# A fused attention and two-MLP kernel: tau awaited later, one more parts buffer, v of block 0 transposed by TensorE, weight casts on ScalarE, the last block's ends reordered

**Profile.** How to read it: one execution, slowest core, us unless ns; L and a number is a source line. 1 busy time by engine, 2 the same in 40 slices (tenths; PEclk the granted TensorE clock), 3 DMA queues, 4 the chain that set the end, 5 groups by cost and what they waited for, 6 DMA issues and landing times.

```text
span 1179.6 us, 14401 instructions
## 1 busy us (share of the span) xinstructions
PE 1160.5 (98%) x5270; PEld 972.2 (82%) x5270; DVE 581.0 (49%) x854; ACT 490.3 (42%) x802; POOL 46.3 (4%) x40
## 2 busy tenths in 40 slices
PE   7999999999999999999999999999999999999998
PEld 6877788888888888888888888888888888888998
DVE  6967535535535534544543543553553553553443
ACT  6764434433433533433433443442443443343342
POOL 0128200000000000000000000000000000000000
PEclk8999999999999999999999999999999999999999
DMA  8840001001000000000000000100100100000000
GB/s 304 316 138 19 1 1 36 1 1 36 0 0 24 11 0 18 18 0 18 18 0 16 20 0 0 36 0 0 36 0 0 31 0 0 18 1 1 19 1 14
DMA packets 59257, 33.90 MB, mean 29 GB/s; under 512 B 50528, under 2 KB 54368, under 8 KB 59232
## 3 DMA queue, kind: packets, MB, share of 16 engines
q1 hardware_dynamic: 58512, 32.38, 9.0%
q10 hardware_dynamic: 720, 1.18, 0.3%
HBM read 27.39 MB, written 6.16 MB: 28 GB/s over the span
## 4 chain that ended last, share of the span: by engine, by line
PE 93%; DVE 3%; ACT 2%; DMA 1%; issue 1%; ACTq 0%; DVEq 0%
PE ps L883 53%; PE pair L917 20%; PE y L917 16%; PE ps L774 2%; DVE act_full L698 1%; DMA tau_t<-in_tau 1%; PE ps L780 1%; PE ps L782 1%; DVE act_lo L687 1%; ACT act_hi L506 1%; PE y L861 0%; ACT wout_hi L475 0%; PE pair L861 0%; DVE val_hi L671 0%; DVE gate_hi L671 0%
## 5 line engine op out<-in xcount | busy, mean ns | idle before, releaser
L506 ACT ACTIVATE act_hi<-act_full 128x512 fp32r<-128x512 f32 (+1 forms) x336 | 209.4, 623 | 370.1 <-DVE act_full L707 207.4
L687 DVE TENSOR_TENSOR act_lo<-act_full,act_hi 128x512 fp32r<-128x512 f32 (+1 forms) x336 | 233.5, 695 | 233.2 <-ACT act_hi L506 233.2
L707 DVE TENSOR_TENSOR act_full<-factor,ps 128x512 f32<-128x512 f32 (+1 forms) x144 | 97.4, 676 | 228.0 <-PE ps L883 227.8
L698 DVE SCALAR_TENSOR_TENSOR act_full<-factor,ps 128x512 f32<-128x512 f32 (+1 forms) x192 | 129.3, 673 | 103.9 <-ACT factor L492 102.8
L492 ACT ACTIVATE factor<-ps 128x512 f32<-128x512 f32 (+1 forms) x192 | 112.9, 588 | 133.9 <-PE ps L883 133.9
L917 PE MATMUL pair<-act_hi,mid_hi 128*128 128x512 f32 (+1 forms) x384 | 148.9, 388 | 3.6 <-DVE act_lo L687 3.5
L917 PE MATMUL pair<-act_hi,mid_lo 128*128 128x512 f32 (+1 forms) x384 | 148.2, 386 | 0.0
L883 PE MATMUL ps<-vt_hi,eff_hi 128*128 128x512 f32 (+1 forms) x384 | 147.9, 385 | 0.0
L883 PE MATMUL ps<-vt_hi,eff_lo 128*128 128x512 f32 (+1 forms) x384 | 147.7, 385 | 0.0
L917 PE MATMUL pair<-act_lo,mid_hi 128*128 128x512 f32 (+1 forms) x384 | 146.2, 386 | 0.0
L883 PE MATMUL ps<-vt_lo,eff_hi 128*128 128x512 f32 (+1 forms) x384 | 145.9, 385 | 0.0
(11 more groups left out here) (107 smaller groups left out, 1308.4 us busy)
## 6 DMA issues: line engine op xcount, KB each, us to landing
v_nat<-in_v SPq DMA_DIRECT2D x44, 128.0 KB, 2.5
out<-y_nat SPq DMA_DIRECT2D x44, 128.0 KB, 2.1
k_raw<-in_k SPq DMA_DIRECT2D x10, 512.0 KB, 6.8
q_raw<-in_q SPq DMA_DIRECT2D x9, 512.0 KB, 7.5
win_raw<-in_moe_w_in SPq DMA_DIRECT2D x8, 256.0 KB, 7.8
mid_raw<-in_moe_w_out SPq DMA_DIRECT2D x4, 512.0 KB, 8.2
gate_raw<-in_moe_w_gate SPq DMA_DIRECT2D x2, 768.0 KB, 4.9
val_raw<-in_moe_w_val SPq DMA_DIRECT2D x2, 768.0 KB, 4.9
```

The source lines that it names most:

```text
L506: nc.scalar.activation(act_hi[:, slot, 0:w], act_full[t % 2][:, 0:w], ACT.Copy)\
L687: nc.vector.tensor_tensor(act_lo[:, slot, 0:w], act_full[t % 2][:, 0:w], act_hi[:, slot, 0:w].bitcast(F32), ALU.subtract)\
L698: nc.vector.scalar_tensor_tensor(act_full[t % 2][:, 0:w], factor[:, 0:w], 1.0, H[bank_of(b)][:, 0:w], ALU.min, ALU.mult)\
L707: nc.vector.tensor_tensor(act_full[t % 2][:, 0:w], factor[:, 0:w], H[bank_of(b + 1)][:, 0:w], ALU.mult)\
```

**Timings so far.**

| | before |
|---|---|
| time, median of 3 | 1180.9 us |
| profiled execution: its own time, its span | 1181.39 us, 1179.6 us |
| PE (TensorE matmul) busy | 1160.5 us, 98% |
| DVE (VectorE) busy | 581.0 us, 49% |
| ACT (ScalarE) busy | 490.3 us, 42% |
| POOL (GpSimd) busy | 46.3 us, 4% |
| mean granted TensorE clock | 0.996 |

**Reference program.**

```python
qn = q / (norm(q, axis=1) + 1e-06)          # q, k, v: 1 x 6016 x 256, float32
kn = k / (norm(k, axis=1) + 1e-06)
s = kn.transpose(0, 2, 1) @ qn / tau        # 256 x 256, channels against channels
a = softmax(s, axis=-1)
x = (v @ a).reshape(6016, 256)
h = x @ moe_w_in                            # 256 x 2048
x = (h * clip(h + 3, 0, 6) / 6) @ moe_w_out # 2048 x 256
g, val = x @ moe2_w_gate, x @ moe2_w_val    # 256 x 1536 each
out = (g * sigmoid(g) * val) @ moe2_w_out   # 1536 x 256
```

**Patch.**

- `tau` is awaited after the last chunk and no longer after the first; the q loads of chunks 2 and 3 move from ScalarE's queue to SyncE's; the loads and casts of `w_in` start two chunks later.
- `parts` has four buffers instead of three. Filler matmuls on `ones` follow each of the first four chunks (3, 3, 4, 3) instead of the first two (3, 3), and ten instead of eight precede them.
- The last two chunks have 4 and 2 tokens instead of 2 and 4. The sum of squares is reduced inside the last chunk to two rows, which two accumulating matmuls add up (`chan_sums` is gone).
- v of block 0 is loaded in whole rows and transposed by TensorE into two PSUM banks, in place of two fillers and one; ScalarE and VectorE cut it from PSUM behind `eff` products 4 and 5.
- The casts of gate and val in block 0 leave VectorE (four of 1536 columns) for ScalarE (twelve of 512, spread over tiles 1 and 3 to 12), and GpSimd follows piece by piece.
- In the last block the two final products of either MLP are reordered so that half 0 of the output ends five matmuls before half 1, its consumers start on it, and two of the four last stores are issued by ScalarE.

```diff
-    FINAL = [2, CH]
+    FINAL = [CH, 2]
...
-    PARTS = 3
+    PARTS = 4
...
-    WARM = 8
+    WARM = 10
+    FILLERS = (3, 3, 4, 3)
+    BY_ACT = 2
+    WIN_FROM = 2
...
-                if c >= RAWS:
+                if c >= BY_ACT:
...
-                piece = c - len(FIRST)
-                if 0 <= piece < IN_PIECES:
+                for piece in win_pieces.get(c, ()):
...
-            load_v(v_b[0])
+            for s in range(BLOCK // P):
+                sp.dma_start(v_rows[:, s, :], v_b[0][P * s:P * (s + 1), :]).then_inc(v_loaded, 16)
...
-            store(BLOCKS - 1, out_short)
+            store(BLOCKS - 1, out_short, GROUPS // 2)
...
-            pool.wait_ge(chunk_cut, CHUNKS)
+            pool.wait_ge(q_diag_ready, CT)
...
-                    pool.wait_ge(gv_hi_ready, CT * n + t + 1)
-                    lo_pieces(flat(raw), flat(hi), flat(lo), t * half, half)
+            for n in range(2 * half):
+                pool.wait_ge(gv_hi_ready, n + 1)
...
+                elif w in (4, 5):
+                    opening_vt(w - 4)
...
+            def gate_val_piece(n):
+                half = F2 * CT // PIECE
+                hi, raw, loaded = ((gate_hi, gate_raw, gate_loaded) if n < half else
+                                   (val_hi, val_raw, val_loaded))
+                act.wait_ge(loaded, 16 * CT)
+                cols = slice(PIECE * (n % half), PIECE * (n % half + 1))
+                nc.scalar.activation(flat(hi)[:, cols], flat(raw)[:, cols], ACT.Copy)\
+                    .then_inc(gv_hi_ready, 1)
+            opening_casts = {0: [(mid_rows, 2)], 2: [(mid_rows, 3)]}
+            for n, t in enumerate((1, 3, 4, 5, 6, 7, 8, 9, 10, 11, 11, 12)):
+                opening_casts.setdefault(t, []).append((gate_val_piece, n))
+            opening_casts[FT1 - AHEAD - 1].append((wout_rows, 0))
...
-                    if opening and t in (0, 1):
-                        mid_rows(2 + t)
-                    elif opening and t in (7, 8, 9):
-                        wout_rows(t - 7)
+                    if opening:
+                        for cast, n in opening_casts.get(t, ()):
+                            cast(n)
...
+                    if last and m == 0:
+                        act.wait_ge(x2_half_done, 1)
+                    else:
+                        act.wait_ge(down_done, i * TILES + FT1)
                     nc.scalar.activation(x2_hi[:, m, 0:w], X2[m][:, 0:w], ACT.Copy)\
                         .then_inc(x2_hi_ready, 1)
...
+                    if opening and j in (0, 2):
+                        wout_rows(1 + j // 2)
...
+            act.wait_ge(y_t_ready, BLOCKS)
+            for g in range(GROUPS // 2, GROUPS):
+                act.dma_start(out_short[:, GC * g:GC * (g + 1)].rearrange("(s p) c -> p s c", p=SQ),
...
-                total = square if c == CHUNKS - 1 else sums
-                nc.vector.tensor_tensor(total[:, 0:n, :], sums[:, 0:n, :], square[:, 0:n, :],
-                                        ALU.add).then_inc(sums_updated, 1)
+                if c < CHUNKS - 1:
+                    out = total if c == CHUNKS - 2 else sums
+                    nc.vector.tensor_tensor(out[:, 0:n, :], sums[:, 0:n, :], square[:, 0:n, :],
+                                            ALU.add).then_inc(sums_updated, 1)
+                else:
+                    nc.vector.tensor_tensor(total[:, 0:2, :], total[:, 0:2, :], total[:, 2:4, :],
+                                            ALU.add).then_inc(sums_halved, 1)
+                    dve.wait_ge(sums_halved, 1)
+                    dve.wait_ge(squared, c + 1)
+                    nc.vector.tensor_tensor(total[:, 0:2, :], total[:, 0:2, :], square[:, 0:2, :],
+                                            ALU.add).then_inc(totals_ready, 1)
...
-                if c == 0:
-                    dve.wait_ge(tau_loaded, 16)
-                    step(nc.vector.reciprocal(inv_tau[:, :], tau_t[:, :]))
...
-            total = q_sq[(CHUNKS - 1) % SQUARES]
-            dve.wait_ge(sums_updated, CHUNKS)
...
+                if 0 <= c - (len(FIRST) + LOOPED - IN_EARLY) < IN_EARLY:
+                    win_remainder(c - (len(FIRST) + LOOPED - IN_EARLY))
+            dve.wait_ge(tau_loaded, 16)
+            step(nc.vector.reciprocal(inv_tau[:, :], tau_t[:, :]))
...
-            for m in range(CT):
-                transpose_v(0, m, BLOCK)
-            def round_half(hi, raw, loaded, t):
-                dve.wait_ge(loaded, 16 * CT)
-                nc.vector.tensor_copy(hi[:, t, :], raw[:, t, :]).then_inc(gv_hi_ready, 1)
+            def opening_vt(m):
+                dve.wait_ge(vt_hi_ready, m + 1)
+                nc.vector.tensor_tensor(vt_lo[:, m, :], VT[m][:, :], vt_hi[:, m, :].bitcast(F32),
+                                        ALU.subtract).then_inc(vt_lo_ready, 1)
...
-                if w == 1:
-                    cut_v(0, BLOCK)
+                if w in (4, 5):
+                    opening_vt(w - 4)
...
+                    if ending and m == 0:
+                        dve.wait_ge(y_half_done, 1)
+                    else:
+                        dve.wait_ge(down_done, i * TILES + TILES)
                     last = nc.vector.transpose(square_cols(y_nat[:, 0:w // SQ, :], m),
                                                Y[m][:, 0:w])
                 last.then_inc(y_t_ready, 1)
...
-                    if opening and t in (0, 2):
-                        round_half(gate_hi, gate_raw, gate_loaded, t // 2)
-                    elif opening and t in (4, 6):
-                        round_half(val_hi, val_raw, val_loaded, t // 2 - 2)
...
-                if c < 2:
-                    keep_busy(3, ones)
+                if c < len(FILLERS):
+                    keep_busy(FILLERS[c], ones)
...
-            pe.wait_ge(chan_sums_ready, 1)
+            pe.wait_ge(totals_ready, 1)
+            totals = q_sq[(CHUNKS - 2) % SQUARES]
...
+                for t in range(2):
+                    last = nc.tensor.matmul(Q_SQ[:, 2 * m:2 * m + 2],
+                                            totals[:, t, P * m:P * (m + 1)], ones[:, 0:2],
+                                            start=t == 0, stop=t == 1)
...
+            def transpose_rows(m):
+                for s in range(BLOCK // P):
+                    last = nc.tensor.transpose(
+                        VT[m][:, P * s:P * (s + 1)],
+                        v_rows[:, s, :].rearrange("p (c t) -> p t c", t=CT)[:, m], ident[:, :])
+                last.then_inc(v_t_ready, 1)
             pe.wait_ge(high_copied, CT)
-            keep_busy(2, ident, A[1])
+            pe.wait_ge(v_loaded, VDMA)
+            transpose_rows(0)
             transpose_e(0)
-            keep_busy(1, ident, A[1])
+            transpose_rows(1)
...
+            def last_two(i, n_tok, w_hi, w_lo, rows, tiles, slots, o, half_done):
+                def product(m, n, w, a, stop=False):
+                    return nc.tensor.matmul(o[m][:, 0:n_tok], straight(w[:, rows[n], :], m),
+                                            a[:, slots[n], 0:n_tok], start=False, stop=stop)
+                pe.wait_ge(act_lo_ready, tiles_done(i, tiles[0]))
+                for w, a in ((w_hi, act_hi), (w_hi, act_lo), (w_lo, act_hi)):
+                    product(0, 0, w, a)
+                product(1, 0, w_hi, act_hi)
+                pe.wait_ge(act_hi_ready, tiles_done(i, tiles[1]))
+                product(0, 1, w_hi, act_hi)
+                product(0, 1, w_lo, act_hi)
+                pe.wait_ge(act_lo_ready, tiles_done(i, tiles[1]))
+                product(0, 1, w_hi, act_lo, True).then_inc(half_done, 1)
+                product(1, 0, w_hi, act_lo)
+                product(1, 0, w_lo, act_hi).then_inc(down_done, 1)
+                product(1, 1, w_hi, act_hi)
+                product(1, 1, w_lo, act_hi)
+                product(1, 1, w_hi, act_lo, True).then_inc(down_done, 1)
...
+                last_two(i, n_tok, wout_hi, wout_lo, rows, [m_tile(j, True) for j in rows],
+                         [slot_of(ring_m(j)) for j in rows], Y, y_half_done)
+            def first_up2(i, n_tok):
+                b = m_bank(0, True)
+                weights = ((gate_hi, gate_lo, b), (val_hi, val_lo, b + 1))
+                def product(w, x, m, bank, start=False, stop=False):
+                    return nc.tensor.matmul(H[bank_of(bank)][:, 0:n_tok], w[:, m, 0:P],
+                                            x[:, m, 0:n_tok], start=start, stop=stop)
+                pe.wait_ge(x2_hi_ready, i * CT + 1)
+                for hi, lo, bank in weights:
+                    product(hi, x2_hi, 0, bank, start=True)
+                    product(lo, x2_hi, 0, bank)
+                pe.wait_ge(x2_lo_ready, i * CT + 1)
+                for hi, lo, bank in weights:
+                    product(hi, x2_lo, 0, bank)
+                pe.wait_ge(x2_hi_ready, i * CT + 2)
+                for hi, lo, bank in weights:
+                    product(hi, x2_hi, 1, bank)
```

(126 more changed lines are left out.)

**Predicted.** TensorE was taken to bound nearly the whole span; start 5.5, its tail 1, folding 2, block 0 4 and end 1.8 sum to 14.3 us, so 1166.6, rounded to 1167 us, range 1162.5 to 1171.5.

**Outcome.** New time over old: 0.9902, so faster.

The changed kernel takes 1168.5 us (median of 4, 1167.69 to 1168.97) against 1180.6 us (1180.09 to 1180.9): ratio 0.9902, 95% interval 0.9886 to 0.9917, so 12.1 us less. The profiled execution took 1167.69 us with a span of 1165.9 us. It is the fastest of its four and is compared with a profile at the upper end of before, so the two traces lie 13.7 us apart, 1.6 us more than the medians.

A forecast was written before the change was run, and what follows sets the result against it.

The forecast's parts named there:

- The start, forecast at 5.5 us: First chunks: the tau load holds the second chunk; chunks could come at the pace of their loads, winning 5.5 us.
- 1 us for its tail: End of the start: the shorter last chunk and sum of squares are ready when the Gram products end, 1 us.
- not near 20.4: Start of chunk 3 on TensorE: expected near 14 to 15 us instead of near 20.4.
- The fourth buffer keeps the gain.: Start: a fourth buffer keeps its gain and lets last chunk and sum of squares be ready in time, 1 us.
- The folding, forecast at 2 us: Folding: ScalarE's cut of v and VectorE's transposes move behind later products; TensorE's transposes fill waiting time; 2 us.
- Block 0, forecast at 4 us of 7: Block 0: about 7 us were lost; twelve ScalarE casts fit in 2.7 us tiles, winning 4 us.
- The rival: Casts lengthen block 0 tiles past 2.7 us, GpSimd slows VectorE, start fillers run critical at low clock: about 1184 us; slower 0.02.
- GpSimd did keep stretching VectorE, as forecast: Block 0: GpSimd, busy 17.61 of 20 us in the middle stretch, keeps stretching VectorE's subtractions.
- The end, forecast at 1.8 us: Last stores: splitting their 1.94 us issue over two queues wins 1 us, overlapped halves about 0.8 us.
- forecast at 0.8: End of the kernel: the overlapped halves of the output give about 0.8 us.

**Why the prediction was right, and where its terms were not.**

The prediction added up 14.3 us and said 1167 us, between 1162.5 and 1171.5; the kernel took 1168.5 us, 12.1 us less than before. The main cause is the removed wait for tau, the scalar by which the scores are divided. VectorE stood 6.38 us behind the first chunk for a load of 0.5 KB that landed 9.7 us after its issue, and with it TensorE, which idled for 4.74 us and then ran at 1.2 GHz until about 19.4 us (granted clock 0.50 from 13.83 to 18.50, 0.54 from there to 19.50, and 1.00 after). With that wait alone moved behind the last chunk the kernel took 1174.9 us against 1181.1 of the kernel before beside it (ratio 0.9955, 0.9939 to 0.9972): about 5.3 us by the ratio, 6.2 by the medians and 7.0 by the traces, where the full change has 12.1 by the medians and 13.7 by the traces. The second cause, worth 2.4 us by the times and 3.4 us in the traces from block 0's first product to its first gate product, is the new schedule of the weight casts in block 0, off VectorE and in small pieces: with the old schedule put back the kernel took 1170.9 us, beside 1168.4 us of the changed kernel with three `parts` buffers.

- **The start, forecast at 5.5 us, and 1 us for its tail.** Right in mechanism, a little low in size: 7.2 us up to the product on the sum of squares. Chunk 3, expected at 14 to 15 us and "not near 20.4", started at 13.72; before, it started at 20.89, and 20.4 is a product of the chunk ahead of it. More fillers (matmuls on ones that only keep TensorE busy) and a low clock were to eat part of the gain; but once TensorE no longer idles for 4.74 us, chunks 1, 2 and 3 all run at 2.4 GHz (0.47 to 0.50 us for a first product; that of chunk 1 took 0.79). The added fillers were no part of the gain: with those of before the changed kernel took 1167.8 us, not slower.
- **"The fourth buffer keeps the gain."** This step failed. With three buffers the changed kernel took 1168.4 us, the same. ScalarE had even then finished with the last chunk by 46.8 us, before TensorE turned at 48.5 to the Gram products of the last two chunks, which are held back to the end. What the early sum and the new order of chunks do is real but small: with tau moved alone, TensorE reached these products at 46.56 and then waited 1.30 us for the sum; in the full change it reached them only at 48.16 and waited for nothing. The changed start costs nearly what the earlier sum returns, 0.2 us apart at 51 us. Of those 1.6 us the later chunk 3 makes 0.9 (13.72 against 12.86), and the fillers behind chunk 3 take 0.67.
- **Two remedies for one wait.** The prediction did not see that moving two q loads to the other queue brings tau sooner by itself. Tau then landed near 8.5 us, and with nothing else changed the kernel of before took 1176.4 us, 4.4 us less by the ratio. So the full change with tau awaited early again lost only 2.4 us by the medians (1170.9; 1.4 us by the ratios, whose intervals overlap), and the place of the wait cannot be priced by taking it back alone: each remedy hides most of the other.
- **The folding, forecast at 2 us.** 1.8 us net. With v cut behind products 4 and 5 (ScalarE at 65.47 instead of 67.77 in a stage that now begins 6.6 us sooner), eight products run back to back: 11.3 us from the first folding product to block 0, against 13.8. The step ahead of it grew by 0.65 us: eight tiny products on the sum of squares instead of four delay the norms by 0.38 us, and VectorE's one-column `exp_bias` took 1.27 us instead of 0.16 while GpSimd cut `w_in`; before, GpSimd had met the `q_diag` pair instead (1.32 us against 0.60). No run isolated these; they are read from the two timelines.
- **Block 0, forecast at 4 us of 7.** 3.4 us by the traces, all of it from the casts' schedule: with the old one put back the stretch took 52.37 us, against 52.35 before and 48.97 after. The casts weighed more on VectorE than their count says: of the four in the kernel before, two took 2.04 and 2.03 us while GpSimd worked, and two 0.95. The rival said that twelve casts on ScalarE would push a tile past 2.7 us. Two tiles did go past it, 3.14 us (87.20 to 90.34, beside GpSimd, with a transpose of v) and 2.98 us (107.54 to 110.52, with two casts); the others took about 2.46 (97.69 to 100.15), so TensorE caught up and idled there for no more than 0.23 us. GpSimd did keep stretching VectorE, as forecast, and the worst of it is the end of the relu tiles:

Timeline of the kernel after, end of the relu tiles: TensorE, ScalarE, VectorE and GpSimd.

```profile
112.30 1.12 ACT L486 ACTIVATE wout_hi<-wout_raw 128x1024 fp32r<-128x1024 f32 x1
113.32 1.15 ACT L460 ACTIVATE vt_hi<-v_t 128x512 fp32r<-128x512 f32 x2
113.73 3.01 POOL L399 TENSOR_TENSOR wout_lo<-wout_raw,wout_hi 128x512 fp32r<-128x512 f32 x2
113.98 3.31 DVE L685 TENSOR_TENSOR vt_lo<-v_t,vt_hi 128x512 fp32r<-128x512 f32 x2 [1.38 <-ACT vt_hi L460]
117.34 0.50 PE L926 MATMUL ps<-vt_lo,eff_hi 128*128 128x512 f32 x1 [1.20 <-DVE vt_lo L685]
```

Two subtractions `vt_lo` took 3.31 us beside `wout_lo`, and TensorE waited for them; with the casts put back, when GpSimd was done by then, the same two took 1.28 us. They also began late, 1.38 us after VectorE was free, because the new schedule puts a `wout_hi` cast of 1.12 us on ScalarE ahead of `vt_hi`. TensorE idled three times here, 0.42, 0.39 and 1.20 us, which is 2.0 of the 2.4 us that it idled in the whole stretch. The Trainium skill's page "SBUF — State Buffer", section "Who interferes with whom", says that a VectorE instruction with two SBUF inputs contends with a GpSimd instruction that reads SBUF, and one with at most one SBUF input, outside the two-port modes, does not. By that rule, this trace agrees: while GpSimd worked from 89.19 to 93.90, `act_lo` with two SBUF inputs took 1.07 us instead of 0.69, and `act_full`, whose second input comes from PSUM, kept 0.69. VectorE in the kernel after:

```profile
91.68 1.07 DVE L721 TENSOR_TENSOR act_lo<-act_full,act_hi 128x512 fp32r<-128x512 f32 x1 [0.70 <-ACT act_hi L532]
92.76 0.69 DVE L732 SCALAR_TENSOR_TENSOR act_full<-factor,ps 128x512 f32<-128x512 f32 x1
```

- **The low clock in block 0.** The clock of 0.91 between 100 and 120 us of the kernel before was no loss of its own: with the casts put back the clock was 1.00, and block 0's stretch was 52.37 us all the same. TensorE idled for 4.4 us of it there and for 2.1 us in the kernel before: what it lost to the low clock, it waited less.
- **The end, forecast at 1.8 us.** 1.3 us from the first gate product of block 0 to the end of the span. The issue of the stores fell from 1.94 to 0.90 us, but the stretch from the first store's issue to the end of the span only from 3.9 to 3.3 us, because the last store outlasts its issue; so 0.6 us and not 1 us. The other 0.7 us, forecast at 0.8, lie in the reordered ends, and most of them at the very last: the first store follows the last matmul after 0.64 us instead of 1.11. Up to that matmul only 0.2 us was won (1044.3 us from the first gate product of block 0, against 1044.5), although TensorE's wait of 0.58 us for `x_hi` in the last block is gone. No run separated these either.

**What to carry to other kernels.**

Look first for an in-order engine that waits early for something needed late: here a load of half a kilobyte held the start of the whole kernel, and the loads issued ahead of it mattered nearly as much as the place of its wait (4.4 against 5.3 us, each changed alone). When several parts of a change act on one wait, add one to the kernel before as well as removing it from the one after, since the others may hide it. Where GpSimd cuts weights in passing, look for VectorE instructions with two SBUF inputs on the critical path beside it: here two of them took 3.31 us instead of 1.28. Weight casts moved off VectorE in small pieces won 2.4 us here; whether the smaller pieces or the other engine did it was not separated.

**What the runs showed of the hardware.**

- The smallest load was the slowest to land in the kernel before's first 14 us: 0.5 KB of tau took 9.7 us behind four q loads on ScalarE's queue, 6.7 us behind two, and a first q load of 128 KB took 2.9 us. The Trainium skill's page "DMA: Bandwidth & Descriptors", section "Queues, rings and completion order", says that on each DMA engine the descriptors of one queue are consumed in order; by that, this trace agrees: in the kernel before tau, issued fifth on its queue, landed near 12.4 us, behind the fourth load, issued near 2.2 and landed 8.4 us later.
- TensorE idle for 1.87 us before chunk 1 with tau awaited early was followed by the low clock although it was working again, whereas 1.35 us idle before chunk 3 with fewer fillers was not; with the q loads moved alone, 3.28 us idle was followed by it as well. The length of the idle time does not decide alone. At the end of block 0's relu tiles the changed kernel idled for 0.42, 0.39 and 1.20 us and kept the high clock; with fewer fillers it idled there for 0.40, 0.38 and 1.21 us and the clock fell (granted 0.50 from 118 to 120 us):

```profile
116.99 0.50 PE L926 MATMUL ps<-vt_lo,eff_hi 128*128 128x512 f32 x1 [1.21 <-DVE vt_lo L685]
117.33 0.59 PE L926 MATMUL ps<-x_hi,gate_hi 128*128 128x512 f32 x1
117.72 0.63 PE L926 MATMUL ps<-x_hi,gate_lo 128*128 128x512 f32 x1
```

In block 0, 1.92 us idle in the kernel before was followed by the low clock, and 1.89 us idle with the casts put back was not. What decides, the runs do not say. The state at chunk 0 varies too: its first product took 0.79 us before and 0.50 with tau awaited late, though the program is the same up to there. So two traces can differ by a microsecond in a stretch that no edit touched.
